# Loading in order of need, and three ways to split expert weights into high and low parts

## The diff under test

- The sync queue carries all loads of the first layer's weights, interleaved with the scan's loads; ScalarE's queue had four of them. ScalarE's queue issues three of the six layout DMAs of step 3.
- The first six chunks (`BY_PE`) get their low part on TensorE: identity by raw chunk (fp32) plus negated identity by `WH`, accumulated in banks 0 to 3, then copied to `WL` by ScalarE. No accumulating transfer is used for them.
- Six chunks are split before the first round instead of nine; chunks 6 to 8, 9 to 12 and 13 to 15 are split in rounds 0, 4 and 8 (before: 9 and 10; 11 and 12; 13 to 15).
- In the second layer chunks 0 to 4 are subtracted by VectorE as before, and 5 to 15 are negated by ScalarE and completed by accumulating transfers. The splits start two blocks earlier.
- The warming matmuls after step 0 go. VectorE's order in steps 3 and 4 of the scan is changed.

```diff
-FIRST = 9
-SPLITS1 = {0: (9, 10), 4: (11, 12), 8: (13, 14, 15)}
-SPLITS2 = {88: (0,), 90: (1,), 92: (2,), 94: (3, 4), 96: (5, 6), 98: (7,), 100: (8, 9), 102: (10,), 104: (11, 12),
-           106: (13, 14), 108: (15,)}
+BY_PE = 6
+FIRST = 6
+SPLITS1 = {0: (6, 7, 8), 4: (9, 10, 11, 12), 8: (13, 14, 15)}
+SPLITS2 = {86: (0,), 88: (1,), 90: (2,), 92: (3,), 94: (4, 5), 96: (6, 7), 98: (8, 9), 100: (10, 11), 102: (12, 13),
+           104: (14, 15)}
+BY_DVE = (0, 1, 2, 3, 4)
+BY_DMA = tuple(f for f in range(FB) if f not in BY_DVE)
...
+        def by_engine(m, f):
+
+            return f in BY_DVE if m else f < BY_PE
...
+        def apart(f):
+
+            return PS[:, 2:4, 0:D_MODEL] if f % 2 else PS[:, 0:2, 0:D_MODEL]
...
-            def add_raw(f):
-                e.wait_ge(S["w_neg"], f + 1)
-                e.dma_start(WL[:, f, :], w[0, f], accum_op=ALU.add).then_inc(s_wl[f], 16)
...
+            def add_raw(m, f):
+                e.wait_ge(S["w_neg"], FB - BY_PE + BY_DMA.index(f) + 1 if m else f - BY_PE + 1)
+                e.dma_start(WL[:, f, :], w[m, f], accum_op=ALU.add).then_inc(s_wl[f], 16)
...
                 for f in SPLITS1.get(n - 3, ()):
-                    add_raw(f)
+                    add_raw(0, f)
+                for f in SPLITS2.get(n - 1, ()):
+                    if f in BY_DMA:
+                        add_raw(1, f)
...
+            load_w(0, 0)
             load_alpha(3)
             load_v(2)
             load_kq(3)
+            load_w(0, 1)
+            load_v(3)
+            load_alpha(4)
+            load_w(0, 2)
+            load_kq(4)
+            load_w(0, 3)
             e.dma_start(CF[:, :], coef.to_broadcast([P, 6])).then_inc(S["coef"], 16)
+            load_v(4)
+            lay_x(0)
             load_w(0, 4)
-            load_alpha(4)
-            load_v(3)
-            load_kq(4)
             load_alpha(5)
+            load_kq(5)
+            lay_x(1)
             load_w(0, 5)
+            lay_x(2)
+            lay_x(3)
+            load_alpha(6)
             load_w(0, 6)
-            load_v(4)
-            load_kq(5)
-            lay_x(0)
             load_w(0, 7)
-            load_w(0, 8)
-            lay_x(1)
             load_v(5)
-            load_w(0, 9)
-            load_w(0, 10)
-            lay_x(2)
-            load_alpha(6)
-            lay_x(3)
-            for f in range(11, FB):
+            for f in range(8, FB):
                 load_w(0, f)
...
+            def split_w(f):
+                e.wait_ge(S["w_high"], f + 1)
+                e.wait_ge(S["neg_ident"], 1)
+                if f >= 2:
+                    e.wait_ge(S["w1_low"], f - 1)
+                for half in range(2):
+                    to, of = apart(f)[:, half, :], slice(half * D_MODEL, (half + 1) * D_MODEL)
+                    e.matmul(to, IDENT[:, :], LOW[:, f, of], start=True, stop=False)
+                    m = e.matmul(to, MINUS[:, :], WH[:, f, of], start=False, stop=True)
+                m.then_inc(S["w_apart"], 1)
...
+                if c == 0:
                     keep_warm(4)
+                for f in ((), (0,), (1,), (2, 3), (4, 5))[c]:
+                    split_w(f)
...
-            for f in range(4):
-                e.dma_start(RAW[:, f, :], w[0, f]).then_inc(s_w[f], 16)
...
                 for f in SPLITS2.get(n, ()):
-                    split_w(1, f)
+                    w_high(1, f)
+                    if f in BY_DMA:
+                        w_neg(1, f)
...
-            for c in range(SPT + 1):
+            for c in range(SPT - 1):
                 scan(c + 2)
                 mask(c, 1)
                 mask(c, 0)
...
+            newton_a(SPT)
+            newton_b(SPT)
+            mask(SPT - 1, 1)
+            mask(SPT - 1, 0)
+            decayed_k(SPT)
+            x_low(SPT - 1)
+            decayed_state(SPT)
+            decayed_q(SPT)
...
+            scan(SPT + 1)
+            scan(SPT + 2)
+            mask(SPT, 1)
+            mask(SPT, 0)
...
                 for f in SPLITS2.get(n - 2, ()):
-                    w_low(f)
+                    if f in BY_DVE:
+                        w_low(f)
```

More of the change, by code:

```diff
@@ L1 @@
+import itertools
 from contextlib import ExitStack
@@ L43 @@
 neg_a abs_b decayed_kt near_one inv_decay decayed_q scanned decayed_state masked0 masked1 x_low x_laid
-ln_decay exp_decay k_copied x_high w_high w_neg w_low
+ln_decay exp_decay k_copied x_high w_high w_neg w_low neg_ident w_apart w1_low
 k_turned scored state_made y_begun y_made hidden summed
@@ L105, in build @@
         IDENT = sb("IDENT", [P, P])
+        MINUS = sb("MINUS", [P, P], F32R)
         CF = sb("CF", [P, 6])
@@ L174, in pool_program @@
             e.memset(CA[:, 5:6], 2.0).then_inc(S["consts"], 1)
-            def add_raw(f):
-                e.wait_ge(S["w_neg"], f + 1)
-                e.dma_start(WL[:, f, :], w[0, f], accum_op=ALU.add).then_inc(s_wl[f], 16)
-            for f in range(FIRST):
-                add_raw(f)
+            def add_raw(m, f):
+                e.wait_ge(S["w_neg"], FB - BY_PE + BY_DMA.index(f) + 1 if m else f - BY_PE + 1)
+                e.dma_start(WL[:, f, :], w[m, f], accum_op=ALU.add).then_inc(s_wl[f], 16)
+            for f in range(BY_PE, FIRST):
+                add_raw(0, f)
             for n in range(BLOCKS):
@@ L198, in pool_program @@
                 for f in SPLITS1.get(n - 3, ()):
-                    add_raw(f)
+                    add_raw(0, f)
+                for f in SPLITS2.get(n - 1, ()):
+                    if f in BY_DMA:
+                        add_raw(1, f)
+            for n in range(BLOCKS, BLOCKS + FB, 2):
+                for f in SPLITS2.get(n, ()):
+                    if f in BY_DMA:
+                        add_raw(1, f)
         def sync_program(e):
@@ L227, in lay_x @@
                 e.wait_ge(S["x_low"], c + 1)
-                for to, of in x_place(c):
+                for to, of in itertools.islice(x_place(c), 3 if c == SPT - 1 else 6):
                     e.dma_start(to.bitcast(F32), of.bitcast(F32)).then_inc(S["x_laid"], 16)
@@ L233, in load_w @@
                     e.wait_ge(S["summed"], BLOCKS - FB + f + 1)
-                e.dma_start((LOW if m else RAW)[:, f, :], w[m, f]).then_inc(s_w[f], 16)
+                e.dma_start((LOW if by_engine(m, f) else RAW)[:, f, :], w[m, f]).then_inc(s_w[f], 16)
             load_alpha(0)
@@ L311, in keep_warm @@
                 for _ in range(count):
-                    e.matmul(bank[0][:, 0:STEP], IDENT[:, :], ONES[:, :], start=True, stop=True)
+                    e.matmul(bank[4][:, 0:STEP], IDENT[:, :], ONES[:, :], start=True, stop=True)
             def transpose_k(c):
@@ L380, in block_in @@
                 if m == 0:
-                    e.wait_ge(s_wl[f], 16)
+                    if f < BY_PE:
+                        e.wait_ge(S["w1_low"], BY_PE)
+                    else:
+                        e.wait_ge(s_wl[f], 16)
                     e.wait_ge(S["x_laid"], 96 * (i + 1) * SPT)
@@ L389, in block_in @@
                 else:
-                    e.wait_ge(S["w_low"], f + 1)
+                    if f in BY_DVE:
+                        e.wait_ge(S["w_low"], BY_DVE.index(f) + 1)
+                    else:
+                        e.wait_ge(s_wl[f], 16 if f < BY_PE else 32)
                     e.wait_ge(S["x2_low"], i - TILES + 1)
@@ L409, in block_out @@
                     e.wait_ge(S["p_made"], BLOCKS)
-                elif f == 0 and m == 0 and i:
+                elif n == 0:
+                    e.wait_ge(S["w1_low"], BY_PE)
+                elif f == 0 and m == 0:
                     e.wait_ge(S["x2_out"], i)
@@ L495, in x_high, with w_high, w1_low, w_neg @@
                 e.activation(outputs(c)[0:ROWS, :, 0, :], Y4[0:ROWS, :, :], ACT.Copy).then_inc(S["x_high"], 1)
-            def split_w(m, f):
+            def w_high(m, f):
                 e.wait_ge(s_w[f], 16 * (m + 1))
[L499 to L502, removed]
+                e.activation(WH[:, f, :], (LOW if by_engine(m, f) else RAW)[:, f, :], ACT.Copy).then_inc(S["w_high"], 1)
+            def w1_low(f):
+                e.wait_ge(S["w_apart"], f + 1)
+                e.activation(WL[:, f, :].rearrange("p (a n) -> p a n", a=2), apart(f), ACT.Copy).then_inc(S["w1_low"], 1)
+            def w_neg(m, f):
+                e.wait_ge(S["w_high"], m * FB + f + 1)
+                e.activation(WL[:, f, :], WH[:, f, :].bitcast(F32), ACT.Copy, scale=-1.0).then_inc(S["w_neg"], 1)
             def rational(n):
@@ L560, in copy_out @@
                              ACT.Copy, scale=-1.0).then_inc(S["out_copied"], 1)
-            for f in range(4):
-                e.dma_start(RAW[:, f, :], w[0, f]).then_inc(s_w[f], 16)
             e.preload_act_table_set("natural_log_exp_and_others")
+            e.wait_ge(S["ident"], 1)
+            e.activation(MINUS[:, :], IDENT[:, :], ACT.Copy, scale=-1.0).then_inc(S["neg_ident"], 1)
             inverse_decay(0)
@@ L567, in scalar_program @@
             copy_kt(0)
```

(55 more changed lines are left out.)

## What the kernel has to compute

```python
for t in range(S):
    state = alpha[:, :, t, :, None] * state + np.einsum('bhd,bhe->bhde', k[:, :, t], v[:, :, t])
    y[:, :, t] = np.einsum('bhd,bhde->bhe', q[:, :, t], state)
...
h = x @ w_in
P = a[0] + a[1] * h + a[2] * h2 + a[3] * h3
Q = 1.0 + np.abs(b[0]) * np.abs(h) + np.abs(b[1]) * h2
x = (P / (Q + 1e-06)) @ w_out
...
h = x @ w_in
sp = np.where(h > 20.0, h, np.log1p(np.exp(np.minimum(h, 20.0))))
out = (h * np.tanh(sp)) @ w_out
```

## The kernel as it stood

| What | Value |
| --- | --- |
| Median of three runs | 972.81 us |
| Profiled execution: its own time, its span | 971.28 us, 969.5 us |
| Busy: TensorE, VectorE, ScalarE, GpSimd | 911.5, 878.6, 666.4, 140.6 us |
| 0 to 40 us: TensorE busy, VectorE, ScalarE, DMA rate | 32.98, 28.82, 24.28 us, 271 GB/s |
| 40 to 63 us: the same | 3.42, 5.21, 3.13 us, 265 GB/s |
| 63 to 84 us: the same | 15.09, 14.43, 18.79 us, 80 GB/s |
| 84 to 105 us: the same | 19.31, 20.00, 19.05 us, 91 GB/s |
| 540 to 620 us (four windows of 20 us added): TensorE, VectorE, ScalarE busy | 68.57, 77.24, 51.96 us |
| 700 to 900 us: TensorE, VectorE, ScalarE busy | 200.00, 190.29, 114.18 us |
| Accumulating transfer `WL<-w`, issue to landing, median | 8.4 us |

### Its profile

One profiled execution on the slowest core, in us unless ns is written; L12 is line 12 of the kernel. 1 busy time (PEld: TensorE's weight loads), 2 busy tenths in 40 slices (PEclk: granted clock), 3 DMA queues, 4 the chain that ended last, 5 costly groups with the idle time before them and its releaser, 6 DMA issues.

```text
span 969.5 us, 14077 instructions
## 1 busy us (share of the span) xinstructions
PE 911.5 (94%) x5126; PEld 739.7 (76%) x5126; DVE 878.6 (91%) x1027; ACT 666.4 (69%) x836; POOL 140.6 (14%) x123
## 2 busy tenths in 40 slices
PE   7557999999999999999999988899999999999997
PEld 7435778877778778878878766788888888888885
DVE  6549999999999999999888999999999999999995
ACT  3739987887877887787897775565555555655552
POOL 0212332222222222222223200000000000000000
PEclk9869999999999999999999999999999999999999
DMA  9984442223322223320214320010010010000000
GB/s 277 258 211 96 86 102 55 53 68 83 96 54 53 86 55 84 73 79 17 82 39 141 98 82 1 33 59 6 1 66 1 1 66 0 33 1 1 34 1 32
DMA packets 41588, 64.62 MB, mean 67 GB/s; under 512 B 4656, under 2 KB 26160, under 8 KB 41520
## 3 DMA queue, kind: packets, MB, share of 16 engines
q1 hardware_dynamic: 38640, 55.86, 20.3%
q0 software_dynamic: 2304, 6.29, 3.6%
q10 hardware_dynamic: 576, 1.57, 0.5%
HBM read 44.83 MB, written 9.44 MB: 56 GB/s over the span
## 4 chain that ended last, share of the span: by engine, by line
PE 51%; DVE 25%; issue 6%; ACT 6%; DMA 6%; SPq 4%; POOL 2%; DVEq 0%; POOLq 0%; ACTq 0%
PE PS L398 8%; PE PS L399 8%; PE PS L400 8%; PE PS L416 8%; PE PS L417 8%; PE PS L418 8%; DVE T L755 4%; DMA LD<-akq 4%; DVE T L745 4%; DVE T L737 3%; POOL T L197 2%; DVE GL L760 2%; SPq L229 2%; DVE T L712 2%; DVE SM L681 1%
## 5 line engine op out<-in xcount | busy, mean ns | idle before, releaser
L398 PE MATMUL PS<-X,WH 128*128 128x512 f32 x576 | 231.7, 402 | 11.3 <-DVE WL L705 7.3
L416 PE MATMUL PS<-GH,WH 128*128 128x512 f32 x576 | 225.3, 391 | 6.2 <-DVE GL L760 4.1
L399 PE MATMUL PS<-X,WH 128*128 128x512 f32 x576 | 225.4, 391 | 0.0
L400 PE MATMUL PS<-X,WL 128*128 128x512 f32 x576 | 225.4, 391 | 0.0
L417 PE MATMUL PS<-GL,WH 128*128 128x512 f32 x576 | 224.4, 390 | 0.0
L418 PE MATMUL PS<-GH,WL 128*128 128x512 f32 x576 | 224.4, 390 | 0.0
L538 ACT ACTIVATE GH<-T 128x1024 fp32r<-128x1024 f32 x96 | 101.7, 1059 | 136.0 <-DVE T L755 133.1
L197 POOL TENSOR_TENSOR T<-T 128x512 f32<-128x512 f32 x96 | 125.5, 1310 | 374.1 <-DVE T L745 126.7
L398 PEld LDWEIGHTS PS<-X,WH 128*128 128x128 f32 x576 | 108.6, 189 | 41.3 <-DVE WL L705 9.5
L416 PEld LDWEIGHTS PS<-GH,WH 128*128 128x128 f32 x576 | 108.4, 188 | 31.5 <-DVE GL L760 6.2
L529 ACT ACTIVATE T<-T,CA 128x1024 f32<-128x1024 f32 x96 | 110.4, 1150 | 30.6 <-POOL T L197 27.6
(11 more groups left out here) (70 smaller groups left out, 1002.6 us busy)
## 6 DMA issues: line engine op xcount, KB each, us to landing
LD<-akq SPq DMA_DIRECT2D x20, 448.0 KB, 4.2
WL<-w POOLq DMA_DIRECT2D x16, 384.0 KB, 8.4
LOW<-w SPq DMA_DIRECT2D x16, 384.0 KB, 3.0
X<-XA SPq DMA_DIRECT2D x42, 144.0 KB, 2.7
RAW<-w SPq DMA_DIRECT2D x12, 384.0 KB, 13.2
x<-XO SPq DMA_DIRECT2D x6, 768.0 KB, 3.7
QK<-x SPq DMA_DIRECT2D x6, 768.0 KB, 4.5
y<-XO SPq DMA_DIRECT2D x6, 768.0 KB, 3.6
```

The lines of the kernel that those rows point to most:

```text
L398: e.matmul(h, WH[:, f, wk], XH[:, b, k, :], start=k == 0, stop=False)
L399: e.matmul(h, WH[:, f, wk], XL[:, b, k, :], start=False, stop=False)
L400: last = e.matmul(h, WL[:, f, wk], XH[:, b, k, :], start=False, stop=k == KT - 1)
L416: e.matmul(bank[j], WH[:, f, wj], GH[:, b, :], start=start, stop=False)
```

## Timing with the edit

Faster: a run takes 2.6% less time than it did.

The changed kernel takes 948.67 us (median of four runs, 947.96 to 948.90) where the kernel before took 973.52 us: the ratio is 0.9743, with a 95% interval of 0.9726 to 0.9760. The profiled execution's span fell from 969.5 to 946.2 us. The forecast was 957 us within 949 to 966, so the direction held and the size did not.

A forecast was written before the change was run, and what follows sets the result against it. The prediction took TensorE to bound the kernel nearly everywhere, with waits at the start and the change of layers. Its terms, 13 - 5 + 8 = 16 us, gave 957 us, 8 times in 10 within 949 to 966 us.

The forecast's parts named there:

- The start: Up to the first expert block: decay load lands near 44 us, block starts near 50 instead of 63.07 us, 13 us won.
- The split on TensorE: At the start: splitting six chunks adds TensorE work, but mostly into its idle time; no separate size given.
- The first rounds: First three rounds: ScalarE splits ten weight chunks instead of seven, costing up to 4.8 us; with chunk 9, 5 us lost.
- The other half of the step: In the first rounds: chunk 9 is accumulated just ahead of its use, counted within the 5 us taken back.
- The change of layers: 540 to 620 us: eleven of sixteen low parts leave full VectorE (10.5 us), ScalarE has room for negated copies; 8 us back.
- The feared other side: Decay load stays behind layouts, TensorE's splits wait for weights, start wins nothing, ScalarE work costs 6 us: about 979 us.

## Afterwards

### Why the forecast had the direction and missed the size

**What caused the measured 24.9 us.** About half was won at the start and half at the change of layers: with nine chunks split early by accumulating transfers, the old order of loads and the old first rounds all put back, and of the start only VectorE's order, three layout transfers on ScalarE's queue and the missing warming matmuls left as changed, the kernel took 961.04 us, still 13.1 us less than the kernel before beside it. At the change of layers, eleven of sixteen low parts went from VectorE, which was full there (77.24 busy us of 80), to DMA engines that stood mostly idle (a share of 0.24 and 0.00 between 560 and 600 us): with all sixteen back on VectorE the kernel took 955.42 us instead of 948.67, and 6.1 of the 12.0 us won between the last scan step and the first output tile were lost. The other 5.9 us are left, by subtraction and not by a run of their own, to the earlier, denser places of the splits. At the start, the low parts of the first six chunks went from accumulating transfers to TensorE, which had idle time there: with the transfers back the kernel took 957.64 us, 9.0 more. The DMA engines were full for the first 60 us before the change, and the nine transfers took 18.3 us of them. With the old order of the loads alone put back it took 951.90 us, 3.2 more.

**The start, forecast 13 us, measured 17.0.** The step read the wait rightly, 19.59 us for one decay load behind weights, layouts and accumulating transfers. Its size was off by 4 us. The forecast let the load land at 44 us because it took the last layout to be released at 38 us. Even before the change that layout was ready at 37.07 us; now it was at 35.2 us, as the first scan step already ran 2.2 us sooner. The load landed at 41.25 us, and the first block followed 4.85 us later instead of 6. The forecast also weighed transfers by bytes. Its 9.5 MB came true (9.65 MB had passed at 41.25 us, by the rates of the windows; before, it was 15.5 MB at 57.62 us, not 14), but bytes miss what the transfers hold up. An accumulating chunk took 2.03 us of all sixteen engines, a plain one 1.22, and while they ran, six small layout issues and two weight issues held the sync queue for 15.1 us. In a kernel that kept nine transfers and the old order, the same eight issues took 5.6 us with ScalarE's splits at their later places and 11.9 us with them back at the old ones, as the first transfer then started at 21.7 us instead of 31.3; the first block moved from 52.80 to 63.82 us and the time from 955.85 to 961.04 us. So there the later places carried a part of the gain that the forecast had not counted. Moved later in the kernel before and nothing else changed, they brought the first block forward by only 2.6 us. And the new order of the loads moved the first block by only 3.05 us.

**The split on TensorE, forecast to fall mostly into its idle time.** It did. TensorE's last batch of score matmuls before the 19.59 us wait started at 37.99 us before and at 37.58 us after, with eight half-chunk splits more in front of them and the warming matmuls of three steps fewer.

**The first rounds, forecast 5 us lost, measured 6.8.** The mechanism was right: three more chunks at 1.6 us of ScalarE's chain each. With two, two and three chunks a round the rounds took 112.7 us, as before the change (112.3), in a kernel that had the rest of the start put back too; with three, four and three, and no load late, they took 118.8 us. From 112.3 to 118.8 TensorE's waits grew by 4.3 us, near the 5 us forecast, and its busy time for the same 670 matmuls by 2.2 us. That second part was not in the forecast, and it is TensorE's clock. In the changed kernel the waits grew by 2.2 us and the busy time by 4.6. After waits of 2.69 and 1.85 us its matmuls ran 0.43 us apart instead of 0.23, two blocks of nine in a row, and the granted clock of 46 to 67 us was 0.83. From 60 to 70 us it was 0.50 of full speed, the lower of TensorE's two levels, 1.2 GHz instead of 2.4. The Trainium skill, "TensorE: Matmul & The Clock Gate", section "Part 1: The HAM clock gate", has idle time bring the engine to that level and activity release it; the trace agrees, as the slow matmuls stand behind the waits. The other half of the step was wrong: nothing waited for chunk 9, whose accumulation was thought to come just in time. A new wait that the forecast had not seen, 2.69 us for the decay load of step 7, costs nothing of its own: with that load moved forward the kernel took 948.27 us, and the next wait for ScalarE grew from 0.58 to 5.52 us in its place.

**The change of layers, forecast 8 us, measured 12.0.** The mechanism was right, and the size of this term is one of the two large misses, with the start's. The forecast took the 7.3 us of waits for low parts as the prize and a part of the rest as lost to a full VectorE. In fact all of TensorE's waits there fell from 12.0 to 3.3 us, and its busy time for the same matmuls from 198.3 to 195.2 us: before, the matmuls that followed a wait of 4.02 us started 0.43 us apart instead of 0.23. ScalarE took the negated copies, 9.3 us, without anyone waiting. The earlier places of the splits, to which the 5.9 us are left that VectorE's relief does not account for, were not in the sum at all.

**The sum.** 17.0 - 6.8 + 1.1 + 12.0 = 23.3 us by the traces, where 13 - 5 + 8 = 16 was forecast; the 1.1 us lie in the further rounds and are not explained. The feared other side, that TensorE's splits would wait for weights, came to one wait of 0.74 us.

### What to carry to other kernels

Price an accumulating transfer by the engine time of its queue, not by its bytes, and ask first whether the DMA engines are full where it runs: low parts made by transfers won 6 to 7 us against VectorE where the DMA engines were mostly idle, and lost 9 us against TensorE where they were full. In a full stretch, reordering loads or starting transfers later may only move the wait. Here the new order of loads gave 3.2 us, and later transfers alone gave 2.6 us at the first block and nothing at the first finished tile, though in another kernel with as many transfers they gave 11.0 and 4.8 us there. Taking the work off the full engines paid more surely. When a wait is removed, look for the second wall behind it before counting its length as gain.

### What the runs showed of the hardware that was not expected

The time that an issue takes on the sync queue is not fixed in these traces. Six layout transfers took it 4.37 us of issuing while accumulating transfers of GpSimd's queue had 24.3% of the sixteen engines' time (30 to 40 us, splits later), and 9.64 us while they had 63.2 to 73.3% (30 to 50 us, the kernel before), though the DMA share was about 1.1 in both kernels. In the four kernels with nine transfers the same six issues took 9.64 and 7.80 us with the splits early, 4.37 and 3.89 us with the splits late. What holds the queue no run shows, but a load behind such issues goes out late: the decay load was issued at 49.29 and 43.51 us with the splits early, at 39.74 and 36.32 us with the splits late.

The effects at the start did not add up in time as they did at the first block. With old order and transfers both put back the first block came 6.2 us later, close to the sum of the two alone, but the kernel took 956.27 us, no more than the 957.64 us with the transfers alone. The next step's decay load fits that (16.32 us to land with the new order and the transfers, 10.74 us with the old), but why the new order shows a gain only without the transfers stays open.
